# The output product of a gated layer by Strassen's seven quarter products, on one core

### What is the reference?

```python
def _moe2_ref(x, w_gate, w_val, w_out):       # x 1792 x 768
    gate = 1.0 / (1.0 + np.exp(-(x @ w_gate)))   # w_gate, w_val 768 x 1536
    val = x @ w_val
    return (gate * val @ w_out).astype(np.float32)   # w_out 1536 x 768
```

### What was edited?

The output product of each chunk is done by Strassen's seven products too: G is cut into two token halves (tiles 0 to 2 and 4 to 6) by two inner blocks, w_out into two inner blocks by two column halves. The middle token tile, 3, is still multiplied directly. A chunk's output product is then 7 products x 3 tiles x 2 pairs x 3 matmuls, and 2 x 4 x 3 for the middle tile. The four sums of w_out's corners are formed by GpSimd in 6 of the expert jobs and written to DRAM. The four sums of G for each pair are formed by GpSimd in layer 2 and split by ScalarE and VectorE. A chunk now streams 44 weight slots (36 before); GpSimd splits the low half of 14 of them. Partial sums that go to more than one quarter stay in SBUF and are added to the rows by GpSimd (9 adds a chunk). The rows lie contiguously in Y and are scattered from there. The weight ring has 7 slots, with 5 of raw weights.

The diff, cut to its core:

```diff
-SLOTS2 = 36
-RING = 9
+SLOTS2 = 44
+OUT_SLOTS = 16
+RING = 7
+RAW_RING = 5
@@ in the experts, GpSimd
+            with pool.Fori(0, OUT_GROUPS) as j:
+                next_rows(j)
+                load_out_corners(nc.gpsimd, j, w_l2[2], c.raw0, c.out_raw_in)
+                rows_asked(j)
+                pool.wait_ge(c.out_raw_in, 32 * (j + 1))
+                out_weight_sums(nc, c, pool, 4 * (j + GROUPS))
+                nc.gpsimd.dma_start(w_sums[bass.ds(j + GROUPS, 1), :, :, :].squeeze(0), c.Sb[:, :, :])\
+                    .then_inc(c.out_sums_written, 16)
...
@@ layer 2, ScalarE
+            def gt_split(P, which):
+                act.wait_ge(prod_pool, summed_up(P, which))
...
+                nc.scalar.activation(sum_at(GH, P, which), g_sum_source(which), ACT.Copy).then_inc(gt_hi, 1)
+            def keep_rows(chunk, j):
...
+                nc.scalar.activation(half_sums(j), ob[j][:, 0:MAIN], ACT.Copy).then_inc(u_kept, 1)
@@ layer 2, VectorE
+            def gt_split(P, which):
+                dve.wait_ge(gt_hi, gt_count(P, which))
+                nc.vector.tensor_tensor(sum_at(GL, P, which), g_sum_source(which),
+                                        sum_at(GH, P, which).bitcast(F32), ALU.subtract).then_inc(gt_lo, 1)
+            def half_sum(chunk, stage_of, j):
+                row_event(chunk, stage_of + j)
+                if stage_of == M7:
+                    dve.wait_ge(pool_added, POOL_ADDS * chunk + j + 1)
...
+            def fourth_rows(chunk, j):
+                row_event(chunk, M4 + j)
+                dve.wait_ge(pool_added, POOL_ADDS * chunk + MID + j + 1)
+                to_rows(chunk, 1, HALVES[0][j], ob[j])
+            def fifth_rows(chunk, j):
+                row_event(chunk, M5 + j)
+                dve.wait_ge(pool_added, POOL_ADDS * chunk + 2 * MID + j + 1)
+                to_rows(chunk, 1, HALVES[1][j], qb[j])
+                to_rows(chunk, 0, HALVES[1][j], qb[j])
+            def third_rows(chunk, j):
+                row_event(chunk, M3 + j)
...
@@ layer 2, GpSimd: one chunk
+                product(P, 0)
+                product(P, 1)
+                for which in POOL_ORDER:
+                    g_sums(P, which)
+                P += 1
+                split(first + 28)
+                split(first + 29)
+                product(P, 0)
...
+                for which in POOL_ORDER:
+                    g_sums(P, which)
+                for k in range(6, 10):
+                    split(first + 28 + k)
...
+                split(first + 28 + 10)
+                for j in range(MID):
+                    add_half_sum(chunk, M6, 0, 1, M3, j)
+                for k in range(11, OUT_SLOTS - DVE_OUT):
+                    split(first + 28 + k)
+                for j in range(MID):
+                    add_half_sum(chunk, M7, 1, 0, M4, j)
+                for j in range(MID):
+                    add_half_sum(chunk, M7, 1, 1, M5, j)
...
                 if chunk == 5:
+                    scatter_main(1, 0, M4)
+                    pool.wait_ge(staged, 2)
+                    scatter(1, MID)
+                    scatter_main(1, 1, M3)
@@ layer 2, TensorE
-                if m >= 4:
+                if chunk and gi == 0 and q < MID:
+                    pe.wait_ge(o_added, added(chunk - 1, M5 + q))
+                elif m >= 4:
                     bank_free(m - 4)
...
+                pe.wait_ge(gt_lo, gt_count(P + 1, 2))
+                one_product(4, ob, sums(2), M1)
+                one_product(6, qb, sums(3), M2)
+                pe.wait_ge(gt_lo, gt_count(P + 1, 4))
+                one_product(8, ob, sums(4), M6)
...
+                pe.wait_ge(gt_lo, gt_count(P + 1, 1))
+                one_product(12, qb, sums(1), M7)
+                one_product(14, ob, lambda X, P_: half_of(X, P_, 1, 1), M4)
```

More of the change, by code:

```diff
@@ L1870, in layer2, with on_dve, low_count @@
         LAST = 2 * 3 * SLOTS2
+        def on_dve(n):
+            r = n % SLOTS2
+            return r < 28 or r >= SLOTS2 - DVE_OUT
+        def low_count(n):
+            chunk, r = divmod(n, SLOTS2)
+            if not on_dve(n):
+                return (OUT_SLOTS - DVE_OUT) * chunk + r - 28 + 1
+            return (28 + DVE_OUT) * chunk + (r if r < 28 else r - (OUT_SLOTS - DVE_OUT)) + 1
+        LAST_OF = {3: L0, 5: M6 + 2, 7: M7 + 2, 11: L1, 13: M5 + 2, 15: M3 + 2}
+        USES = [u for u in range(OUT_SLOTS) if u not in LAST_OF]
@@ new lines, in multiplied, with summed_up, wait_used, wait_low @@
+        def multiplied(P, i):
+            return 6 * P + i + 1
+        def summed_up(P, which):
+            return 6 * P + 2 + POOL_ORDER.index(which) + 1
+        def wait_used(eng, n):
+            chunk, r = divmod(n, SLOTS2)
+            if r >= 28 and r - 28 in LAST_OF:
+                eng.wait_ge(o_done, EVENTS * chunk + LAST_OF[r - 28] + 1)
+            else:
+                eng.wait_ge(w_used, (28 + len(USES)) * chunk + (28 + USES.index(r - 28) if r >= 28 else r) + 1)
+        def wait_low(eng, n):
+            eng.wait_ge(c.w_lo if on_dve(n) else out_lo, low_count(n))
@@ L1872, in splits_at, with added, first_chunk, half_sums @@
+        def added(chunk, event):
+            m5 = event - M5
+            return ADDS * chunk + event + 1 + (0 if m5 < 0 else min(m5 + 1, MID))
+        def first_chunk(chunk):
+            return chunk % 3 == 0
+        def half_sums(j):
+            return tmp[:, 0, j, 0:MAIN]
         def splits_at(chunk, gi, q):
             first = chunk * SLOTS2
-            if gi:
-                return [first + 7 * gi + q + 7]
-            r = {0: [5, 6], 1: [], 2: [], 3: [7, 8], 4: [9], 5: [10, 11], 6: [12, 13]}[q]
@@ L1878, in splits_at, with split_between @@
[L1878 to L1883, removed]
+            if chunk == 0 and gi == 0:
+                return {3: [7, 8], 4: [9], 5: [10, 11], 6: [12]}.get(q, [])
+            return [first + 7 * gi + q + 6]
+        def split_between(chunk, u):
+            n = chunk * SLOTS2 + 28 + u + 6
+            return [n] if n < LAST else []
@@ new lines, in b_splits_at, with b_split_between, half_of @@
+        def b_splits_at(chunk, gi, q):
+            if chunk == 2 and gi == 3:
+                return {2: [(0, 0)], 3: [(0, 1), (0, 2)], 4: [(1, 0)], 5: [(1, 1)], 6: [(1, 2)]}.get(q, [])
+            if chunk == 3 and gi == 0 and 3 <= q < 6:
+                return [(B_ORDER[1][6], q - 3)]
+            return []
+        def b_split_between(chunk, u):
+            rest = [(i, k) for i in B_ORDER[1][2:6] for k in range(3)]
+            return rest[u:u + 1] if chunk == 2 else []
+        def half_of(X, P, f, t):
+            at = (0, PART - MAIN)[t]
+            return X[:, P % 2 + 2 * f, at:at + MAIN]
@@ L1895, in split @@
             def split(n):
[L1896 to L1903, removed]
+                wait_used(act, n - RING)
@@ L1911, in keep @@
                     else:
-                        act.wait_ge(g_lo, 4 * (P - 1) + 1)
+                        act.wait_ge(gt_lo, 4 * P)
                 if P == 0 and gate:
                     act.wait_ge(c.t_sum, 12)
[L1915 to L1919, removed]
-                nc.scalar.activation(tmp[:, 1 - gate, 0, :], bank_of(n)[:, 0:HT], ACT.Copy).then_inc(kept_out, 1)
@@ L1922, in row_half @@
[L1922 to L1936, removed]
+                if P == 0:
+                    act.wait_ge(b_lo, 9 if gate else 21)
@@ L1976, in _ @@
                                 b_split(0, B_ORDER[0][q + 3], k)
+                        for b in b_splits_at(chunk, gi, q):
+                            b_split(1, *b)
                         if q == 0:
@@ L1986, in _ @@
                             (sigmoid if gate else g_split)(P, 2)
[L1987 to L1990, removed]
+                P = 2 * chunk + 1
+                for u in range(OUT_SLOTS):
+                    if u == 0:
+                        g_split(P, 3)
+                    if u == 3:
+                        for j in range(MID):
+                            keep_rows(chunk, j)
+                    for m in split_between(chunk, u):
                         split(m)
-                    for b in following[2 * i:2 * i + 2]:
+                    if 1 <= u <= 4:
+                        gt_split(P, T_ODD[u - 1])
+                    for b in b_split_between(chunk, u):
                         b_split(1, *b)
[L1994 to L1997, removed]
+                    if chunk == 3 and u == 6:
+                        stage_rows(0)
+                if chunk == 5:
+                    stage_rows(1)
         @block.vector
@@ new lines, in fifth_rows, with rows_out @@
+            def fifth_rows(chunk, j):
[5 more added lines that the diff above has]
+                row_event(chunk, M3 + j)
+                own_add(chunk, M5 + j)
+                to_rows(chunk, 0, HALVES[1][j], ob[j])
+            def rows_out(chunk, u):
+                if u == 3:
+                    for j in range(MID):
+                        first_rows(chunk, j)
+                if u == 4:
```

(128 more changed lines are left out.)

380 lines of the change are left out of this document (260 added, 120 removed).

### What does the profiler show before the change?

How to read it: one execution, slowest core, us unless ns; L and a number is a source line. 1 busy time by engine, 2 the same in 40 slices (tenths; PEclk the granted TensorE clock), 3 DMA queues, 4 the chain that set the end, 5 groups by cost and what they waited for, 6 DMA issues and landing times. The chain is left out here.

```text
span 1118.5 us, 21900 instructions
## 1 busy us (share of the span) xinstructions
PE 1096.7 (98%) x7248; PEld 972.8 (87%) x7249; DVE 765.7 (68%) x1410; ACT 602.1 (54%) x1445; POOL 361.5 (32%) x361
## 2 busy tenths in 40 slices
PE   8999999999899999999999999999999999999997
PEld 7666666666599999999999899999999999999997
DVE  7788888887775556565557875575579674673762
ACT  6878787887755556564556742341344443441431
POOL 6988889887421011001105012010002002000002
PEclk9999999999999999999999999999999999999999
DMA  5466756653267767777677441331331334331312
GB/s 128 109 180 180 196 146 163 164 149 97 70 170 202 194 185 192 193 201 192 189 190 178 116 118 50 107 113 51 106 102 42 115 103 149 113 100 52 110 38 98
DMA packets 241187, 149.65 MB, mean 134 GB/s; under 512 B 56606, under 2 KB 236958, under 8 KB 241126
## 3 DMA queue, kind: packets, MB, share of 16 engines
q1 hardware_dynamic: 236646, 133.80, 44.4%
q0 software_dynamic: 3568, 14.82, 4.4%
q10 hardware_dynamic: 912, 0.23, 0.1%
HBM read 128.29 MB, written 20.53 MB: 133 GB/s over the span
## 5 line engine op out<-in xcount | busy, mean ns | idle before, releaser
L2198 PE MATMUL qb<-BH,l_WH 128*128 128x448 f32 x504 | 185.5, 368 | 0.0
L2199 PE MATMUL qb<-BL,l_WH 128*128 128x448 f32 x504 | 185.2, 368 | 0.0
L2200 PE MATMUL qb<-BH,l_WL 128*128 128x448 f32 x504 | 185.2, 368 | 0.0
L1903 ACT ACTIVATE l_WH<-stream 128x384 fp32r<-128x384 f32 x209 | 100.9, 515 | 127.6 <-PE ob L2221 102.4
L2139 POOL TENSOR_TENSOR quads<-quads 128x448 f32<-128x448 f32 x24 | 30.6, 1277 | 382.3 <-DVE quads L2007 382.3
L2007 DVE TENSOR_TENSOR quads<-qb,quads 128x448 f32<-128x448 f32 x168 | 100.0, 619 | 67.9 <-PE qb L2200 67.8
L2003 DVE TENSOR_TENSOR l_WL<-stream,l_WH 128x384 fp32r<-128x384 f32 x209 | 121.2, 598 | 20.4 <-ACT l_WH L1903 20.4
L877 ACT ACTIVATE PR<-sc,negmax 112x448 f32<-112x448 f32 x192 | 120.6, 640 | 19.1 <-DVE negmax L586 18.4
L1737 PE MATMUL yb<-HH,W2H 128*128 128x256 f32 (+1 forms) x384 | 112.9, 294 | 0.4 <-DVE W2L L1677 0.4
L2219 PE MATMUL ob<-l_WH,GH 128*128 128x384 f32 x336 | 112.5, 335 | 0.4 <-DVE Y L2087 0.4
L1737 PE MATMUL hb<-XH,W1H 128*128 128x256 f32 (+1 forms) x384 | 110.7, 288 | 2.0 <-issue 1.1
(11 more groups left out here) (282 smaller groups left out, 2521.1 us busy)
## 6 DMA issues: line engine op xcount, KB each, us to landing
raw<-in_moe_w_dram SPq DMA_DIRECT2D x68, 384.0 KB, 4.9
stream<-in_moe_w_dram SPq DMA_DIRECT2D x48, 512.0 KB, 4.6
stream<-w_sums SPq DMA_DIRECT2D x92, 192.0 KB, 2.4
w_sums<-Sb SPq DMA_DIRECT2D x12, 768.0 KB, 6.1
stream<-in_moe_w_out_dram SPq DMA_DIRECT2D x48, 192.0 KB, 2.4
stream<-in_moe_w_val_dram SPq DMA_DIRECT2D x36, 192.0 KB, 2.7
stream<-in_moe_w_gate_dram SPq DMA_DIRECT2D x33, 192.0 KB, 2.5
raw<-in_q_dram SPq DMA_DIRECT2D x24, 224.0 KB, 3.1
```

What stands on the lines that cost most here:

```text
L2198: nc.tensor.matmul(bank, wh, bh, start=(k == 0), stop=False)
L2199: nc.tensor.matmul(bank, wh, bl, start=False, stop=False)
L2200: mm = nc.tensor.matmul(bank, wl, bh, start=False, stop=(k == 2))
```

### How long did it take before?

| what | before |
|---|---|
| time, median of 3 runs | 1117.48 us |
| the profiled execution | 1120.0 us, its span 1118.5 us |
| TensorE matmul busy | 1096.7 us (98%) |
| VectorE busy | 765.7 us (68%) |
| ScalarE busy | 602.1 us (54%) |
| GpSimd busy | 361.5 us (32%) |
| granted TensorE clock, mean | 0.995 |
| first and last start of an output matmul | 676.1 and 1111.7 us |

### What was predicted before the run?

TensorE was taken to set layer 2's time: 1117.5 - 18.6 (fewer matmuls) + 6 (chunk ends) + 2 (second part's token splits) + 1 to 4 (tail) gave about 1109 us, range 1101 to 1120 us.

### Did it help?

Change in run time: +1.0%.

The kernel after takes 1129.51 us (median of 4 runs, 1128.4 to 1131.0) against 1117.95 us for the kernel before in the same rounds: ratio 1.0105, 95% interval 1.0092 to 1.0118. It is 1% slower, where 1109 us was forecast. The profiled execution took 1128.4 us, its span 1126.9 us.

The account below looks back on a forecast made before the run.

Parts of the forecast that it names:

- The saving on TensorE: Layer 2's output phases: 18 x 6 = 108 fewer matmuls at 0.172 us, 18.6 us off the path.
- The ordinary chunk ends: Five chunk ends of layer 2: TensorE stands 1 to 1.5 us at each, 6 us in all.
- the tail: Kernel end: seven GpSimd scatters at 0.97 us each after its adds; some 4 us longer, summed as 1 to 4.
- The term for chunk 2: Output phase where the second part's tokens are split as well: 2 us more of TensorE standing.
- VectorE's load: Output phase of layer 2 before the change: VectorE works 13.56 us of 29.0 us, GpSimd nothing.
- priced as if alone: VectorE in an output phase: 26 adds at about 0.55 us, some 13 splits at 0.6 us, about 22 us.
- The way to the other side that I had named: Output phases: GpSimd operations at 1.4 us overrun by some 4 us each, about 1121 us; slower by over 0.2%: 0.14.
- my 1.1 us: Output phase: estimated time of a GpSimd operation of 384 columns; 21 of them make 23 us.

### Why was the prediction wrong?

**The saving on TensorE was right.** 108 matmuls fewer at 0.172 us were to give 18.6 us, 3.1 a chunk. Where GpSimd's splits were replaced by fills, the output phase took exactly the 26.0 us that 150 matmuls need, against 29.1.

**The ordinary chunk ends were right, the tail nearly.** I had put 1 to 1.5 us of TensorE's standing on each. The five output phases other than chunk 2's took 26.9 to 27.4 us, 0.9 to 1.4 over 26.0. I had put 1 to 4 us on the tail, because GpSimd has seven scatters to issue after its last add, at 0.97 us each. They came every 1.27 us; the tail grew by 4.1 us, and shrank again from 10.2 to 6.2 us when the last chunk was computed directly. The layer's first products, on which I had put nothing, grew by 1.2 us; TensorE waited 0.9 us there for VectorE's adds.

**The term for chunk 2 was mis-sized, and that is the error.** I wrote "with 2 us more where the second part's tokens are split as well". This output phase took 41.5 us, 14.5 over the 27.0 or so of the others, and held up the products behind it by another 2.1: about 16.6 us for my 2. Without it the kernel would have come to about 1113 us; with the token splits and sums of that phase shortened it measured 1113.3. That one phase is the main cause of the slowdown, and three things make it:

- *The phase had no room, and I had read another one.* I took VectorE's load, 13.6 us of 29, from an ordinary output phase. In chunk 2's VectorE was already busy 27.9 of 30.1 us, since most splits of the second part's tokens lie there. The change puts 12 more adds and the 4 splits of G's sums on top and pushes 9 other splits out of the phase, so VectorE's own work hardly grew: by an estimate from the operations' lengths it went from 26.7 to 28.2 us, or about 25 without the 3.5 us in which neighbours overlap. That alone nearly fills a phase that was to last 26.
- *VectorE's operations were priced as if alone.* An operation that reads two SBUF tiles mostly waits while GpSimd reads SBUF; one that takes an input from PSUM does not: the adds of 384 columns took 0.54 us with GpSimd idle and 0.55 beside it. Beside GpSimd such a split took 1.36 us and beside a GpSimd that only fills 0.56. A split of 16 columns took 0.99 us beside a reading GpSimd and 0.16 alone, and as a fill without reads 0.07. In the 41.5 us of chunk 2's phase VectorE's waits come to 15.3 us where they were 4.0 before, by an estimate that takes from each operation's length what its form takes with GpSimd idle. GpSimd was busy for 8.2 us of that phase before and for 36.8 after. The Trainium skill, page "SBUF — State Buffer", section "Who interferes with whom", says that a VectorE instruction with two SBUF inputs contends with a GpSimd instruction that reads SBUF, and not with one that only writes it; the trace agrees on both halves, by the 1.36 and 0.56 us. The sign of it was in the kernel before: of this phase's 15 splits from Y, five beside GpSimd's token sums took 0.94 to 1.57 us, and ten behind them 0.61 to 0.62.
- *Waits brought the clock down.* TensorE stood for 2.5, 2.2 and 4.8 us, and after the first two and from within the third the granted clock was at 0.50, the level of 1.2 GHz. Against an output phase of 26.0 us without waits and products of 52.1, chunk 2 lost 17.6 us; about 11 of them are waits and about 5 matmuls at half pace. I had counted waits at their own length.

**How much is whose.** Cutting the token splits to 16 columns brought the phase from 41.5 to 32.3 us, clock included. Taking VectorE's reads in them away as well brought 30.3, and cutting GpSimd's six token sums 27.9. In the kernel before the same cut of the splits gave 1 us of phase and nothing measurable in all (0.9999, 0.9989 to 1.0008), so it is the meeting of the splits with the change that costs. The first step took away the splits' work, about 6.3 us of VectorE's (14 splits, 0.61 us down to 0.16), and not their waits, which came to 9.3 us against 7.5 before the cut. No run takes away the waits and keeps the work, so what the waits alone are worth in time is not measured. With GpSimd's weight splits turned into fills, which took away part of VectorE's waits and part of GpSimd's own time, the phase took 35.1 us.

**The way to the other side that I had named was the wrong one.** I had GpSimd overrunning every phase by 4 us, 1121 us. GpSimd's operations did come out above my 1.1 us, at 1.16 for a split and 1.3 for a sum of G, but the ordinary phases held; the overrun came once, on VectorE.

**What the change is worth where it fits.** With the direct product kept in chunk 2 the kernel took 1116.7 us (ratio 0.9979, 0.9967 to 0.9990), and with chunk 5 direct too 1114.1 us (0.9962, 0.9950 to 0.9974), against 1129.5 us for Strassen's product in all six chunks.

### What carries over to other kernels?

When a change moves work from a full engine to its neighbours, add up each neighbour's load for every repetition of the phase, not for a typical one: one phase that also does something else can cost more than all the others gain. Price a VectorE operation with two SBUF inputs beside a GpSimd that reads at about twice its length (here 0.61 us became up to 1.4), and take the load of the two engines together. Moving such operations from GpSimd to VectorE did not shorten VectorE's waits here (5.4 us a phase with none moved, 7.2 with six, 5.7 with fourteen); the moved ones read two SBUF tiles as well. The form with less work need not be used everywhere; keeping the old one in the phases without room gave the faster kernel here.

### What did the runs show of the hardware?

- The commonest wait was the same for each size of operation: 448 columns took 1.43 us where 0.61 is its length alone, 384 columns 1.36 where 0.55 is, 16 columns 0.99 where 0.16 is, so 0.8 us. Not every operation pays it: some right behind one that had waited ran at their own length beside the same GpSimd, and some waited 0.4 us only. GpSimd pays too: its splits took 1.02 us alone and averaged 1.32 us in chunk 2's phase.
- One form hardly waited: the product of gate and value, which also reads two SBUF tiles, went from 0.63 to 0.69 to 0.78 us beside a reading GpSimd. No run here says why.
- Single waits of TensorE of 2.5 and 2.2 us, in a stream of matmuls otherwise dense, were each followed by a granted clock of 0.50 for over 3 us. It is not so each time: with three splits moved to VectorE, a wait of 2.5 us in the same phase was not, and one of 3.8 us some microseconds later was.
- The change moves 168.57 MB for 149.65, a part of it in the experts, where a slice of the page reaches 253 GB/s (202 before); layer 2 started no later for it.
